# VectorE's order within an attention head: the four row maxima in a row and the low half of q last, with TensorE's first maximum product and its row product moved

## What was changed

In VectorE's program the first reduction comes ahead of `copy_row`, `invert` ahead of the third reduction, and `split_q_lo` goes from the place between the second and the third reduction to the place behind the fourth. In TensorE's program the first maximum product (of head i + 2) opens the turn of head i, the row product (of head i + 1) follows the first two pieces of scores, and the second maximum product comes ahead of scores 3 and 4. No instruction is added or taken away.

```diff
@@ TensorE
             for i in range(NHEAD):
                 ahead = i + 2 < NHEAD
+                if ahead:
+                    head_max(i + 2, (0,))
+                head_scores(i, (0, 1))
                 if i + 1 < NHEAD:
                     head_row(i + 1)
-                head_scores(i, (0, 1, 2))
-                if ahead:
-                    head_max(i + 2, (0,))
-                head_scores(i, (3, 4))
+                head_scores(i, (2,))
                 if ahead:
                     head_max(i + 2, (1,))
+                head_scores(i, (3, 4))
                 head_pv(i, (0, 1))
@@ VectorE
             for i in range(NHEAD):
+                if i + 2 < NHEAD:
+                    head_reduce(i + 2, 0)
                 if i + 1 < NHEAD:
                     copy_row(i + 1)
-                if i + 2 < NHEAD:
-                    head_reduce(i + 2, 0)
                 if i + NBUF < NHEAD:
                     cast_hi(i + NBUF)
                 if i + 2 < NHEAD:
                     head_reduce(i + 2, 1)
-                if i + NBUF < NHEAD:
-                    split_q_lo(i + NBUF)
-                if i + 2 < NHEAD:
-                    head_reduce(i + 2, 2)
                 if i:
                     invert(i - 1)
                 if i + 2 < NHEAD:
+                    head_reduce(i + 2, 2)
                     head_reduce(i + 2, 3)
+                if i + NBUF < NHEAD:
+                    split_q_lo(i + NBUF)
                 if WFIRST <= i < NHEAD - 1:
                     split_wm_lo(i - WFIRST, WPIECE if i < NHEAD - 2 else WLAST)
```

## What the kernel has to compute

```python
scores = scale * np.matmul(q, k.transpose(0, 1, 3, 2))
mask = block_i >= block_j
scores = np.where(mask, scores, -1000000000.0)
scores = scores - np.max(scores, axis=-1, keepdims=True)
attn = np.exp(scores)
attn = attn / (np.sum(attn, axis=-1, keepdims=True) + 1e-09)
return np.matmul(attn, v).astype(np.float32)
```

## The kernel as it stood

| what | value |
|---|---|
| time, median of 3 runs | 835.19 us (833.88 to 835.35) |
| the profiled execution: time, and the span of its profile | 833.99 us, 832.0 us |
| busy share of the span: TensorE, VectorE, ScalarE, GpSimd | 91%, 60%, 42%, 20% |
| 150 to 200 us (heads in steady state): TensorE busy, VectorE busy | 45.19, 42.54 of 50 us |
| the same stretch: granted clock, DMA share | 1.00, 0.48 |
| VectorE in one head: `copy_row`, first reduction (two instructions), `cast_hi`, second reduction | 0.27, 0.62, 0.76, 0.55 us |
| and: `split_q_lo`, third reduction, `invert`, fourth reduction, `split_wm_lo` | 1.80, 0.68, 0.19, 0.69, 0.54 us |
| GpSimd in one head: `split_k`, `normalise` | 1.40, 1.67 us |

### Profiler output for the unedited kernel

How to read it: one execution, slowest core, us unless ns; L and a number is a source line. 1 busy time by engine, 2 the same in 40 slices (tenths; PEclk the granted TensorE clock), 3 DMA queues, 4 the chain that set the end, 5 groups by cost and what they waited for, 6 DMA issues and landing times.

```text
span 832.0 us, 12894 instructions
## 1 busy us (share of the span) xinstructions
PE 755.5 (91%) x3991; PEld 662.6 (80%) x3992; DVE 495.2 (60%) x777; ACT 349.3 (42%) x651; POOL 166.2 (20%) x181
## 2 busy tenths in 40 slices
PE   5989999989899999999999992499999999999993
PEld 4777777777699999999999991378888888888882
DVE  8787888888478685848484638432212574444261
ACT  4566666666563524344251400232122554334240
POOL 4244444444210000000010000202212222212201
PEclk9999999999999999999999996599999999999997
DMA  5555556443000000010000011486110066251000
GB/s 181 163 169 173 178 164 191 155 142 111 23 16 1 1 26 14 1 39 1 38 2 38 1 39 54 139 301 254 38 38 30 38 228 240 69 197 37 26 13 9
DMA packets 42326, 74.37 MB, mean 89 GB/s; under 512 B 9335, under 2 KB 19735, under 8 KB 42277
## 3 DMA queue, kind: packets, MB, share of 16 engines
q1 hardware_dynamic: 38676, 64.30, 23.2%
q0 software_dynamic: 3600, 9.44, 3.4%
HBM read 65.30 MB, written 10.56 MB: 91 GB/s over the span
## 4 chain that ended last, share of the span: by engine, by line
PE 71%; DVE 21%; issue 3%; DMA 2%; ACT 1%; POOL 1%; POOLq 0%; DVEq 0%; SPq 0%; ACTq 0%
PE ps L670 19%; PE ps L671 19%; PE ps L672 19%; DVE negm L1004 6%; DVE aug L1031 5%; PE ps L601 3%; DVE hi L1026 3%; DVE negm L1007 2%; PE ps L779 2%; PE ps L602 2%; PE ps L660 2%; PE ps L623 2%; DVE sig L1165 1%; DMA we_raw<-w 1%; PE ps L576 1%
## 5 line engine op out<-in xcount | busy, mean ns | idle before, releaser
L623 PE MATMUL ps<-pT,v_sb 128*128 128x320 f32 (+4 forms) x448 | 112.3, 373 | 0.0
L623 PEld LDWEIGHTS ps<-pT,v_sb 128*128 128x128 f32 (+1 forms) x448 | 76.6, 193 | 19.1 <-issue 7.8
L1004 DVE TENSOR_REDUCE negm<-ps 128x1 fp32r<-128x128 f32 (+3 forms) x128 | 58.7, 482 | 32.9 <-PE ps L576 32.9
L670 PE MATMUL ps<-we_hi,hT_hi 128*128 x176 | 72.0, 409 | 3.2 <-DVE hT_lo L1345 3.2
L670 PE MATMUL ps<-we_hi,xgT_hi 128*128 x176 | 72.6, 412 | 2.3 <-DVE xgT_lo L1339 2.3
L803 ACT ACTIVATE pT<-ps 128x256 f32<-128x256 f32 (+2 forms) x192 | 62.5, 389 | 27.4 <-PE ps L602 27.0
L671 PE MATMUL ps<-we_lo,xgT_hi 128*128 x176 | 70.4, 400 | 0.0
L672 PE MATMUL ps<-we_hi,xgT_lo 128*128 x176 | 70.3, 400 | 0.0
L672 PE MATMUL ps<-we_hi,hT_lo 128*128 x176 | 70.2, 399 | 0.0
L671 PE MATMUL ps<-we_lo,hT_hi 128*128 x176 | 70.2, 399 | 0.0
L976 ACT ACTIVATE hT_hi<-ps 128x1024 fp32r<-128x1024 f32 x22 | 22.6, 1025 | 109.6 <-PE ps L779 109.6
(11 more groups left out here) (198 smaller groups left out, 1670.5 us busy)
## 6 DMA issues: line engine op xcount, KB each, us to landing
we_raw<-w SPq DMA_DIRECT2D x12, 2048.0 KB, 10.1
qk_raw<-qkT SPq DMA_DIRECT2D x32, 576.0 KB, 4.1
v_sb<-v SPq DMA_DIRECT2D x16, 320.0 KB, 4.6
inv<-inv_scratch SPq DMA_DIRECT2D x32, 144.0 KB, 4.4
y_scratch<-ytok SPq DMA_DIRECT2D x6, 768.0 KB, 3.5
wm_raw<-w_k SPq DMA_DIRECT2D x8, 256.0 KB, 4.5
wm_raw<-w_v SPq DMA_DIRECT2D x8, 256.0 KB, 5.0
wm_raw<-w_r SPq DMA_DIRECT2D x4, 256.0 KB, 4.9
```

What stands on the lines that cost most here:

```text
L623: last = mm(ps[:, OUTB + half, q0 - 256 * half:q1 - 256 * half], v_sb[0:rows, j % 2, c, cols], pT[0:rows, i % 2, at + q0:at + q1], start=( ...
L670: mm(dst, a_hi, b_hi, start=(k == 0), stop=False)
L1004: last = vec.tensor_reduce(negm[:, i % 2, t:t + 1], ps[:, bank, col:col + keys], AX.X, ALU.max, negate=True)
```

## Timing with the edit

Change in run time: -0.4%.

The changed kernel took 831.01 us (median of 18 runs, 827.21 to 835.71), the kernel before 834.55 us beside it (median of 18, 832.69 to 836.96): a ratio of 0.996 with a 95% interval of 0.9942 to 0.9978, so 3.5 us or 0.4% faster. The direction is that of the prediction, the size a quarter of the 14 us forecast.

A forecast was written before the change was run, and what follows sets the result against it. No engine was full; a ring of waits bound the kernel at 6.58 us a head. A new ring of 0.86 + 1.8 + 3.4 = 6.05 us, up to 6.2, would save 14 us over about 29 heads: 821 us, range 815 to 834.

The forecast's parts named there:

- 14 us forecast: Whole kernel: 0.4 to 0.55 us saved in each of about 29 heads, 12 to 16 us, taken as 14.
- The wait of TensorE for the fourth reduction and the slow split of q form one ring, and the change opens it: Steady heads: TensorE's 0.65 us wait and VectorE's 1.07 us wait are one ring, containing the 1.80 us split; TensorE's wait goes.
- The split becomes cheaper, 0.75 to 1.0 us, since GpSimd is through by then: VectorE's split of q: starts about when GpSimd has finished, takes 0.75 to 1.0 us instead of 1.80 us.
- A new ring through the DMA of the sums takes most of the slack: Row copy to row copy: the reciprocal, now early, waits for a DMA queued 0.86 us behind, landing 1.8 us later.
- 6.05 us, up to 6.2 us a head: New ring's time per head, the upper value where normalising still holds the split up.
- 0.86 + 1.8 + 3.4: New ring's terms in us: row copy's end to DMA queued, DMA landing, reciprocal through row copy with a 0.75 us split.
- 5.93 us a head is TensorE's floor: TensorE in steady heads: 6.58 us a head without its 0.65 us wait for the fourth reduction leaves 5.93 us.
- The other side: Slower outcome, chance 0.14; strongest way: split stays 1.8 us, new ring 7.1 us, 0.5 us more per head, about 849 us.

## Looking back

### Why the prediction had the direction right and the size four times too large

**The main cause of the outcome.** A ring is here a chain of waits that goes round the engines once a head and so sets the time of a head. The change opened one ring and closed another that is almost as long. The reciprocal of the sums now stands ahead of the third reduction, and it waits for a small DMA that SyncE queues only after the row copy. VectorE then stands for 33.9 us in 29 heads, where it had stood 31.3 us for the maximum products before. A head went from 6.60 to only 6.47 us. With the reciprocal moved behind the split of q the kernel took 820.8 us, and with the sums' DMA merely queued ahead of the row's it took 818.4 us, against 831.0 us for the change and 834 to 835 us for the kernel before. Queued one place later, behind a load of 576 KB, it took 884.9 us.

**"The wait of TensorE for the fourth reduction and the slow split of q form one ring, and the change opens it": right.** VectorE's wait for the maximum products fell from 31.3 to 3.0 us. The kernel with TensorE's part alone, in which the split stays where it was, kept 1.79 us for the split and was 4.2 us slower than before.

**"The split becomes cheaper, 0.75 to 1.0 us, since GpSimd is through by then": right in the mean, loose in the single head.** It took 0.93 us against 1.73 before. But it was 0.74 us in half of the heads and longer in the others, in each of which GpSimd's normalising had begun first and was still running; in three it was above 1.4 us.

**"A new ring through the DMA of the sums takes most of the slack": right in its make-up.** Its undisturbed parts (row copy to issue of the sums' DMA, issue to reciprocal, reciprocal to split of q, split to next row copy) add up to 1.13 + 1.80 + 1.34 + 1.67 = 5.94 us, near the 6.05 us that were summed. With VectorE's part alone, the last part grew by 0.67 us and a head took 1.13 + 1.82 + 1.34 + 2.34 = 6.64 us, so the ring is serial.

**"6.05 us, up to 6.2 us a head": the step that failed.** It measured 6.47 us. The sum took each part at its undisturbed value, and allowed 0.15 us for GpSimd. In the sum's own terms, 0.86 + 1.8 + 3.4, the landing measured 2.08 us in place of 1.8 and the rest behind it 3.53 us in place of 3.4. Against the undisturbed values three stretches were longer: the landing of the sums (1.80 taken, 2.08 us measured in the mean, with 11 of 30 at 2.1 to 3.3), the way from reciprocal to split (1.34 against 1.43, all of it from two heads in which TensorE's clock had fallen to 1.2 GHz after waits of 1.17 and 1.63 us), and from split to row copy (1.67 against 1.83, GpSimd holding the split). Together 0.53 us a head, which over 28 heads is 15 us, against a gain of 18 us that 5.94 us a head would have brought. The median of the landing came from a trace in which nobody depended on this DMA, and in which it always fell into the same quiet moment: the DMA engines were busy for at most 14% of the first microsecond behind its issue, and no packet of an instruction queue began within 1.4 us behind it.

**Why the landings became late.** Not for the loads of q, k and v: with those left out, 7 of 31 were still late, and a head took 6.40 us. All 11 late landings of the changed kernel had a packet of an instruction queue that began at the issue or up to 1.1 us behind it, and none of the others did; in the kernel before, the nearest began 1.50 us behind. With the reciprocal moved behind the split, and with the sums' DMA queued first, 24 of 34 late landings had no such packet, and in 23 of these the DMA engines were busy with other traffic right behind the issue. No run moved the fetches or this traffic alone, so the cause of the late landings stays open.

**"5.93 us a head is TensorE's floor": a little too high, without effect here.** With the sums' DMA queued first, TensorE's row product came 5.79 us after the one before in every second head. It came 6.25 us after as a rule in the others, and no kernel ran its heads below 5.93 us in the mean.

**The other side.** The time named for it, 849 us, needed the split to stay at 1.8 us in every head; two heads of 28 had 1.72 us. What the slow side did look like was the kernel with the sums' DMA one place later.

### What to carry to other kernels

When an instruction is moved up in an engine's program, look up what it waits for and on which queue that is issued: a move that shortens one ring can put a DMA that had slack into another, and the order on the queue (here two lines of SyncE's program, worth 12 us) belongs to the same change. Take the parts of a ring that is about to bind with their spread, not with the median of a time in which they were free, since every late one is paid and none is made up. Two halves of a reordering can each cost time alone and gain together, so neither half alone judges the whole.

### What the runs showed of the hardware that was not expected

- A 2.2 KB DMA, the one that spreads the sums, took 1.8 to 1.9 us in 30 of 30 heads in one schedule and 2.1 to 3.3 us in 11 of 30 in another, with the same transfers in each head. The late ones fell together with packets of an instruction queue, and landed 0.7 to 1.2 us behind such a packet's end. In two faster schedules 24 of 34 late landings had no such packet, and in 23 of the 24 the DMA engines were busy for about half or more of the first microsecond.
- The same DMA, queued 0.45 us later and behind a 576 KB load, was 3.6 us on its way in place of 1.8.
- A single wait of TensorE of 1.63 us, up to 80.2 us, was followed by a granted clock of 0.50 from 82 to 84 us, and the way from reciprocal to split in the head behind it took 1.23 us longer. The length of the wait did not settle it: 1.18 us up to 206.1 us was followed by no fall, and with TensorE's part of the change alone, three of the heads with a wait of 0.92 us saw one and the others none.
- Two instructions of GpSimd and VectorE that share a stretch did not share it evenly: the one that began first mostly kept its time (1.40 us for GpSimd, 0.75 us for VectorE), and the other ended behind it. Not always: in the two heads of the changed kernel in which the split of q began 0.6 us behind the normalising, the normalising took 1.71 us, too, in place of 1.40.
